# First loads of k, w3 and w_out issued by ScalarE's queue instead of SyncE's

## The edit

Seven loads leave SyncE's program and stand at the head of ScalarE's, ahead of its first computation; their semaphores and destinations are the same. SyncE's later loads of k, w3 and w_out stay where they are.

```diff
+        wo_v = moe_w_out.rearrange("(c t p) n -> c p t n", t=2, p=P)
         @block.sync
         def _(sp):
...
-            wo_v = moe_w_out.rearrange("(c t p) n -> c p t n", t=2, p=P)
             load_heads(q3, q, ld_q, 0, 0)
-            load_heads(k3, k, ld_k, 0, 0)
             sp.dma_start(beta_sb[:, :], beta.rearrange("(a h) -> a h", a=1).to_broadcast([P, H])).then_inc(ld_const, 16)
             load_z(0, 0)
             sp.wait_ge(dve_const, 1)
             load_values(0, 0)
-            load_stage(0, w3_rows(0))
-            load_stage(1, wo_v[0])
-            sp.dma_start(w_out_early.rearrange("p (t n) -> p t n", t=2), wo_v[1]).then_inc(ld_early, 16)
             sp.wait_ge(t_done, TU_FIRST)
             load_stage(0, wo_v[3])
...
         @block.scalar
         def _(act):
             def copy(dst, src, scale=1.0):
                 return act.activation(dst, src, ACT.Copy, scale=scale)
+
+            for a in range(2):
+                act.dma_start(k3[:, 0:4, a, :], k[0, a, 0:4 * P].rearrange("(j p) d -> p j d", p=P)).then_inc(ld_k, 16)
+                act.dma_start(k3[0:LAST, 4, a, :], k[0, a, 4 * P:S]).then_inc(ld_k, 16)
+            act.dma_start(stage[0][:, :], moe_w3[0:P, :]).then_inc(ld_stage[0], 16)
+            act.dma_start(stage[1][:, :].rearrange("p (t n) -> p t n", t=2), wo_v[0]).then_inc(ld_stage[1], 16)
+            act.dma_start(w_out_early.rearrange("p (t n) -> p t n", t=2), wo_v[1]).then_inc(ld_early, 16)
```

## What the kernel has to compute

```python
scores = np.where(causal, -1e9, scale * q @ k.T);  a = softmax(scores)
mem_out = (phi(q) @ M_prev) / (phi(q) . z_prev + 1e-6)
x  = g * mem_out + (1 - g) * (a @ v)            # g = sigmoid(beta), to 1152 x 512
x  = ((x @ w1) * (x @ w2)) @ w3 @ w_out          # 512 -> 1024 -> 1024 -> 512
out = sum_e p[:, e] * (relu(x @ w1[e]) @ w2[e])  # 4 experts, p = domain_probs, normalized
```

## Where the time went without the edit

| what | value |
|---|---|
| median of 3 runs | 787.84 us (786.82 to 789.91) |
| span of the profiled execution | 783.2 us (its own time is not given) |
| TensorE matmul busy | 746.9 us, 95% of the span |
| VectorE, ScalarE, GpSimd busy | 340.9, 272.1, 116.9 us |
| chain that ended last | TensorE 86%, VectorE 5%, ScalarE 3%, SyncE's queue 1%, DMA 1% |
| TensorE busy from 0 to 16 us | 11.36 us of which none before 4 us |

### Profiler output for the unedited kernel

One profiled execution on the slowest core, in us unless ns is written; L12 is line 12 of the kernel. 1 busy time (PEld: TensorE's weight loads), 2 busy tenths in 40 slices (PEclk: granted clock), 3 DMA queues, 4 the chain that ended last, 5 costly groups with the idle time before them and its releaser, 6 DMA issues.

```text
span 783.2 us, 11318 instructions
## 1 busy us (share of the span) xinstructions
PE 746.9 (95%) x4184; PEld 677.4 (86%) x4184; DVE 340.9 (44%) x614; ACT 272.1 (35%) x571; POOL 116.9 (15%) x137
## 2 busy tenths in 40 slices
PE   4789899999989999999999999999999999999998
PEld 3678777777779999999999888998889988899886
DVE  6788888878874221222342222422214222152111
ACT  4667767777662221221332201322003220042100
POOL 3255555455530000002000000000000000000000
PEclk9899999999999999999999999999999999999999
DMA  4431232122231000000330110301203002010011
GB/s 132 132 88 40 57 96 68 32 89 67 64 94 41 1 1 1 1 1 4 104 107 1 55 54 0 107 0 38 69 0 107 0 28 79 0 54 0 22 44 54
DMA packets 44171, 37.87 MB, mean 48 GB/s; under 512 B 32752, under 2 KB 33776, under 8 KB 44144
## 3 DMA queue, kind: packets, MB, share of 16 engines
q1 hardware_dynamic: 44144, 37.52, 16.3%
HBM read 35.15 MB, written 2.36 MB: 48 GB/s over the span
## 4 chain that ended last, share of the span: by engine, by line
PE 86%; DVE 5%; issue 3%; ACT 3%; SPq 1%; DMA 1%; DVEq 0%; POOL 0%; ACTq 0%; POOLq 0%
PE ps L1155 26%; PE ps L1166 25%; PE ps L1110 13%; PE ps L1123 6%; PE ps L991 4%; PE ps L950 3%; PE ps L938 3%; PE ps L965 2%; PE ps L931 2%; DVE ht_lo L661 1%; DVE negmax L740 1%; DVE wb_lo L661 1%; PE ps L1007 1%; ACT wb_hi L469 1%; ACT acc L513 1%
## 5 line engine op out<-in xcount | busy, mean ns | idle before, releaser
L639 ACT ACTIVATE ht_hi<-ps 128x384 fp32r<-128x384 f32 x96 | 47.3, 492 | 233.4 <-PE ps L1155 233.4
L1155 PE MATMUL ps<-xt_hi,wa_hi 128*128 128x384 f32 x384 | 128.3, 334 | 0.0
L1155 PE MATMUL ps<-xt_hi,wa_lo 128*128 128x384 f32 x384 | 128.3, 334 | 0.0
L1155 PE MATMUL ps<-xt_lo,wa_hi 128*128 128x384 f32 x384 | 128.3, 334 | 0.0
L1166 PE MATMUL ps<-wb_hi,ht_hi 128*128 128x512 f32 x288 | 112.1, 389 | 0.0
L1166 PE MATMUL ps<-wb_lo,ht_hi 128*128 128x512 f32 x288 | 112.1, 389 | 0.0
L1166 PE MATMUL ps<-wb_hi,ht_lo 128*128 128x512 f32 x288 | 112.0, 389 | 0.0
L901 DVE SCALAR_TENSOR_TENSOR ht_lo<-ps,ht_hi 128x384 fp32r<-128x384 f32 x96 | 53.4, 557 | 121.9 <-ACT ht_hi L639 121.9
L912 DVE SCALAR_TENSOR_TENSOR acc<-ps,dpe,acc 128x512 f32<-128x512 f32 x36 | 27.0, 751 | 154.1 <-PE ps L1166 154.1
L1155 PEld LDWEIGHTS ps<-xt_hi,wa_lo 128*128 128x128 f32 x384 | 72.1, 188 | 0.1
L1155 PEld LDWEIGHTS ps<-xt_lo,wa_hi 128*128 128x128 f32 x384 | 72.1, 188 | 0.1
(11 more groups left out here) (130 smaller groups left out, 1303.8 us busy)
## 6 DMA issues: line engine op xcount, KB each, us to landing
stage<-in_moe_w_dram SPq DMA_DIRECT2D x48, 512.0 KB, 3.6
out_dram<-acc SPq DMA_DIRECT2D x9, 256.0 KB, 2.0
q_sb<-in_q_dram SPq DMA_DIRECT2D x16, 128.0 KB, 2.3
k_sb<-in_k_dram SPq DMA_DIRECT2D x16, 128.0 KB, 2.3
v_sb<-in_v_dram SPq DMA_DIRECT2D x16, 128.0 KB, 2.2
stage<-in_moe_w_out_dram SPq DMA_DIRECT2D x3, 512.0 KB, 4.6
z_sb<-in_z_prev_dram SPq DMA_DIRECT2D x8, 64.0 KB, 3.9
acc<-in_moe_w_out_dram SPq DMA_DIRECT2D x1, 512.0 KB, 5.4
```

The costliest lines, as they stand in the source:

```text
L639: act.activation(ht[0][:, ff * T + t * NC:ff * T + (t + 1) * NC], ps[:, j % 4, 0:NC], ACT.Relu)\
L1155: m = pe.matmul(ps[:, j % 4, 0:NC], wa[x][:, c * F + ff * P:c * F + (ff + 1) * P], xt[y][:, c * T + t * NC:c * T + (t + 1) * NC], start=c ...
```

## Forecast, written ahead of the run

It took TensorE to bound the whole span, but the first microseconds to wait on loads. M_prev's gain of 0.5 to 1.5 us less up to 1.1 us on ScalarE gave about 0.5 us gained: 787.4 us, range 785.4 to 789.6.

## On the chip

Change in run time: +0.4%.

The kernel got slower: 790.74 us median (788.50 to 791.74, 18 runs) against 786.95 us (784.57 to 789.91, 18 runs) before, a ratio of 1.004 with a 95% interval from 1.0029 to 1.0052. The profiled execution took 791.03 us, of which its span is 789.2 us.

A forecast was written before the change was run, and what follows sets the result against it.

The forecast's parts named there:

- the chain from SyncE's issues through M_prev to GpSimd and VectorE: First microseconds: SyncE issues loads one by one; GpSimd's z times phi waits for M_prev, the last, and VectorE stands behind it.
- the table load may stand behind ScalarE's seven issues: ScalarE's start: if the 1.28 us activation table load follows the issues, identity and transposes come near 6.1 us, 1.1 us later.
- what the start loses stays: Everything after the start shifts by the start's net change, about 0.5 us gained, and keeps its length.
- M_prev's landing: SyncE's queue: issued 2.4 us earlier without k's loads, M_prev lands at 10 to 11 us, gaining 0.5 to 1.5 us.
- all first loads: Start: about 2.4 MB at the busiest stretch's 312 GB/s need nearly 8 us, so M_prev lands later than 8.9 us.
- the last load of SyncE's queue: Start: M_prev was taken as the last of SyncE's loads, issued one after another from the first of q.
- The sum: Start: 0.5 to 1.5 us gained on M_prev, up to 1.1 us lost on ScalarE, together about 0.5 us gained.
- The way to a slower time: Start: table load behind the issues, early weights holding back q and M_prev; both branches 1 to 2 us later, about 789.5 us.
- the band of 0.5%: Whole kernel: time within 0.5% of before, chance 0.91; faster by over 0.5% had 0.04, slower 0.05.

## Looking back

### Why the prediction was wrong

The main cause of the 3.8 us lost is the early issue of w3 and w_out. On ScalarE's queue their 1.5 MB is in flight beside SyncE's small loads and holds back M_prev, for which GpSimd and then VectorE wait. M_prev landed at 13.94 us instead of 11.30. With only k moved the kernel took 786.19 us, no slower than the kernel before in the same comparison (787.01); with only the weights moved, behind ScalarE's copy of the identity, it took 790.54, there because q and k came late. With k and the 0.5 MB of w3 moved, and the 1 MB of w_out left on SyncE's queue, it took 787.03, so a third of the early bytes cost nothing that can be told.

In the traces 2.63 us is GpSimd's later start, and six score matmuls that took 1.81 instead of 1.06 us add 0.75; late in attention 3.16 us is left of it. The remaining 0.6 us of the difference of the medians was not traced.

What held:

- That the start is bound by the chain from SyncE's issues through M_prev to GpSimd and VectorE: after the change this chain still ends last.
- That the table load may stand behind ScalarE's seven issues: it did. The issues ended at 4.92 us (foreseen 4.5), and the identity came at 6.25 us (foreseen 6.1 in that case).
- That what the start loses stays: the late transposes of attention stood 3.16 us later in the profile after. In the run of the whole change with ScalarE's identity copied ahead of its loads, M_prev landed 4.07 us later than before and these transposes started 4.06 us later.

What failed, in order of weight:

- The mis-sized term is M_prev's landing. The forecast had it issued 2.4 us earlier and landing at 10 to 11 us, and counted 0.5 to 1.5 us gained (against 11.30 us the landing gives 0.3 to 1.3). It was issued only 0.45 us earlier, because two v issues took 1.40 and 1.63 us instead of 0.5 to 0.6, and it needed 5.65 us instead of 2.56: 2.64 us lost.
- Behind that landing stood an estimate that all first loads, at the 312 GB/s of the busiest window before, need nearly 8 us. That rate was not held: after the change the windows from 0 to 12 us moved 110, 178 and 305 GB/s, the last weights landed at 13.1 us and M_prev behind them, so the loads took some 12 us from the first bytes, at about 2 us. The forecast also called M_prev the last load of SyncE's queue. It was the last of the small ones: before, the order of one queue had put the weights behind it. With the weights in a second queue they were served beside v and M_prev.
- The sum netted the two branches, a gain on M_prev against a loss on ScalarE. They run side by side and only the later counts. ScalarE's branch was 0.99 us late at the first scores (11.73 against 10.74 us), but VectorE still stood idle for 2.58 us behind GpSimd, so that delay was hidden. Copying the identity ahead of ScalarE's seven loads brought the q transposes from 6.66 back to 5.33 us, and the kernel still took 791.4 us.
- The way to a slower time that the forecast named, the table load behind the issues and early weights holding back q and M_prev, was right for the table load and for M_prev, but priced at 1 to 2 us. After the change q was hardly held back: its large loads landed in 2.7 instead of 2.2 us, and TensorE waited for the identity and not for q. The measured time lies above its 789.5 us and above the range. As a ratio the change is 0.4%, inside the band of 0.5% to which the forecast gave 0.91, though on the other side than it expected.

The Trainium skill, "DMA: Bandwidth & Descriptors", section "Queues, rings and completion order", says that a DMA engine goes round the queues that have work for it, a packet at a time. After the change SyncE's queue moved 0.69 MB in 2864 packets in the first 16 us, 241 bytes each on average, and where only the weights were moved, ScalarE's queue carried 1.57 MB in 688, 2.3 KB each. If the packets that the profile counts are those of the page, which no run here shows, taking turns by packets would by estimate give the weights most of the bytes. The Trainium skill's section "Issuing engines are not separate DMA queues" on the same page says that issuing from several engines saves only the sequencer's time; the trace agrees as to the rate, for the best of 40 slices of the first 16 us moved 398 GB/s after and 415 before. Neither the turns themselves nor why issues stretch is seen in a trace of this case.

### What to carry to other kernels

Moving the bulky, late-needed loads of a queue to a second one gives up the order that one queue had: here M_prev landed at 11.30 us with the weights behind it in its queue and at 13.94 us with them in another. So look for what is needed first among the loads that stay, and keep the bulk behind it in time, not only in another queue. A second queue for small loads alone was worth 0.5 us at most in the trace, while the change with its 1.5 MB of early weights cost 3.8 us. When two branches meet, take the later one for the sum; a gain on one doesn't pay for a loss on the other. And don't price a whole stretch of loads at the rate of its busiest window: here 312 GB/s was assumed, and the first 8 us moved 110 and 178.

### What the hardware showed unexpectedly

An issue isn't a fixed price. v's issues on SyncE take 0.4 to 0.6 us; with 1.5 MB in flight from ScalarE's queue single ones took 1.40 and 1.63 us, 1.94 with only the weights moved and 2.46 with the identity copied ahead of ScalarE's loads (below: the identity first), and everything behind them in the queue waited.

VectorE's small operations for the gate, 0.15 to 0.17 us before, took far longer when GpSimd's product of 128x640 elements had started ahead of them: 1.41 us with only k moved, 1.51 with k and w3 moved. Both ended within 0.03 us of the end of that product (12.31 against 12.28 us, 12.69 against 12.66). So an earlier M_prev paid little in these runs: the product then ran into these operations. Why they wait isn't shown.

The profile after also has a change in TensorE's granted clock late in attention. The windows show it (stretch and its length, then busy time and count of TensorE, its weight loads, VectorE, ScalarE and GpSimd, then the granted clock, DMA share, GB/s):

```profile
230.00:232.00 2.00, 1.15 (x7) 0.73 (x7) 1.56 (x4) 1.67 (x3) 0.00 (x0) 1.00 0.70 170
232.00:234.00 2.00, 1.88 (x9) 1.56 (x9) 1.82 (x3) 1.61 (x4) 0.00 (x0) 0.58 0.38 154
...
242.00:245.00 3.00, 3.00 (x18) 3.00 (x17) 0.57 (x3) 0.49 (x1) 0.00 (x0) 0.91 0.07 25
```

TensorE, busy 1.15 of 2 us just before, falls from the full level (2.4 GHz) to half (1.2 GHz) between 232 and 233 us and is back by 243. From the 216 us mark, where after was 3.16 us late, to the experts' first matmul (384.1 us before, 390.1 after) the gap grows to 6.0 us. The profile of before reads 1.00 there and has its half-clock stretch from 22 to 29 us. The profiles with only the weights moved (0.71 from 236 to 244 us) and with the identity first (0.57) show the late stretch too, those with only k or with k and w3 moved don't. One profile for each kernel doesn't say how often it comes, and its cause wasn't tried. Over all runs the mean granted clock was 0.992 after and 0.993 before, and the medians differ by 3.8 us and not by 6.0, so it is unlikely that this stretch costs its 2.8 us in every execution of after and in none of before.

Last, a granted clock of 1.00 in the first 30 us is not borne out by the matmuls. Three transposes of one shape in the chain, each with the window around them, before and then after:

```profile
24.61 0.88 PE ps L965 x3
24.00:26.00 2.00, 1.40 (x7) 1.33 (x8) 0.75 (x2) 0.95 (x4) 0.00 (x0) 0.50 0.22 45
...
28.02 0.87 PE ps L969 x3
28.00:30.00 2.00, 1.98 (x11) 1.91 (x11) 0.58 (x2) 0.66 (x2) 0.00 (x0) 1.00 0.41 61
```

They take the same time at 0.50 as at a reading of 1.00; late in attention, at 1.00, three of them take 0.52 us. The six score matmuls of 1.81 us are of this kind: they start 0.24 us apart after and 0.13 us apart before and with the identity first (1.05 to 1.06 us in all). By its matmuls TensorE first came to the faster pace at about 15 us before and at about 31 us after, though both profiles read 1.00 ahead of these times as well. TensorE had been idle for 2.26 us ahead of the six in the slow case and for 2.75 us with the identity first, so the idle time alone doesn't explain it. What sets the moment stays open.
